# Attention and two MLPs: two plain units moved among the first Strassen products, splits and weight loads moved forward, weight sums moved back

**Profile.** The page is one execution under the profiler, slowest core; times in us unless marked ns, Lnnn a source line. Parts: engine busy times, 40 slices in busy tenths (PEclk is TensorE's granted clock), DMA queues, the critical chain, the costliest instruction groups (busy, mean ns, idle before and its releaser), DMA issues.

```text
span 1083.0 us, 18850 instructions
## 1 busy us (share of the span) xinstructions
PE 1059.8 (98%) x7196; PEld 1030.5 (95%) x7196; DVE 838.8 (77%) x1269; ACT 525.7 (49%) x863; POOL 118.3 (11%) x134
## 2 busy tenths in 40 slices
PE   8899989999999989999999999999999999999998
PEld 6788979999999989999999899999999999999998
DVE  6767698697698996958687799575798987768593
ACT  3545456565576744444444455242455544444441
POOL 0011241000024410000000251000125100000000
PEclk9999989999999999999999999999999999999999
DMA  8767636546258646161622453424468452525301
GB/s 215 215 193 202 199 125 182 151 132 181 98 173 279 201 136 230 58 207 53 204 77 74 155 188 122 164 97 173 141 214 261 146 190 88 205 88 187 105 30 44
DMA packets 91785, 167.41 MB, mean 155 GB/s; under 512 B 8656, under 2 KB 74192, under 8 KB 91184
## 3 DMA queue, kind: packets, MB, share of 16 engines
q1 hardware_dynamic: 87088, 149.42, 41.9%
q10 hardware_dynamic: 4608, 16.78, 4.8%
HBM read 103.25 MB, written 62.91 MB: 153 GB/s over the span
## 4 chain that ended last, share of the span: by engine, by line
PE 85%; DVE 10%; DMA 3%; issue 2%; ACT 1%; ACTq 0%; SPq 0%; DVEq 0%
PE ps L691 39%; PE ps L624 33%; PE ps L579 5%; PE ps L533 3%; PE ps L556 2%; DVE o L1049 2%; PE ps L545 2%; DMA w_raw<-in_w_up 2%; PE ps L563 1%; DVE s L1080 1%; DVE w_lo L1018 1%; DVE g L1087 1%; DVE o L1043 1%; DMA w_raw<-in_w_down 1%; DVE G L1057 0%
## 5 line engine op out<-in xcount | busy, mean ns | idle before, releaser
L691 PE MATMUL ps<-o,w_hi 128*128 128x384 f32 x1792 | 455.2, 334 | 4.1 <-issue 2.3
L624 PE MATMUL ps<-o,w_hi 128*128 128x384 f32 x1568 | 405.9, 340 | 5.8 <-DVE g L1007 2.8
L691 PEld LDWEIGHTS ps<-o,w_hi 128*128 128x128 f32 x1792 | 323.2, 188 | 5.7 <-issue 2.9
L691 PE MATMUL ps<-o,w_lo 128*128 128x384 f32 x896 | 299.3, 334 | 0.0
L624 PEld LDWEIGHTS ps<-o,w_hi 128*128 128x128 f32 x1568 | 284.0, 190 | 11.6 <-issue 6.6
L812 ACT CAST o<-G 128x768 fp32r<-128x768 f32 x224 | 186.2, 838 | 217.8 <-PE ps L691 174.1
L1049 DVE TENSOR_TENSOR o<-G,o 128x768 fp32r<-128x768 f32 x224 | 213.8, 969 | 98.0 <-ACT o L812 97.8
L624 PE MATMUL ps<-o,w_lo 128*128 128x384 f32 x784 | 264.1, 337 | 0.0
L691 PEld LDWEIGHTS ps<-o,w_lo 128*128 128x128 f32 x896 | 168.2, 188 | 0.0
L624 PEld LDWEIGHTS ps<-o,w_lo 128*128 128x128 f32 x784 | 148.8, 190 | 0.0
L1080 DVE TENSOR_TENSOR s<-s,ps 128x384 f32<-128x384 f32 x168 | 90.4, 550 | 57.2 <-PE ps L624 56.8
(11 more groups left out here) (70 smaller groups left out, 1026.6 us busy)
## 6 DMA issues: line engine op xcount, KB each, us to landing
g_dram<-g SPq DMA_DIRECT2D x256, 192.0 KB, 2.0
G<-g_dram SPq DMA_DIRECT2D x128, 384.0 KB, 4.5
qk<-in_qk_t SPq DMA_DIRECT2D x42, 330.0 KB
w_raw<-in_w_up ACTq DMA_DIRECT2D x16, 512.0 KB, 4.2
w_raw<-in_w_down ACTq DMA_DIRECT2D x16, 512.0 KB, 4.6
v_win<-in_v_w SPq DMA_DIRECT2D x42, 192.0 KB, 4.1
x<-d SPq DMA_DIRECT2D x16, 384.0 KB, 2.4
x<-x SPq DMA_DIRECT2D x4, 1536.0 KB, 6.8
```

The lines of the kernel that those rows point to most:

```text
L624: last = nc.tensor.matmul(ps[:, u_bank(J, op), 0:TH], wt, ot, start=(n == 0 and op in (1, 2, 5)), stop=(n == 5), skip_group_check=True)
L691: last = nc.tensor.matmul(ps[:, banks.start + e, 0:TH], wt, ot, start=(fresh and c == 0 and i == 0), stop=(c == CH - 1 and i == 2), skip_g ...
```

**Timings so far.**

| | us |
|---|---|
| median of 3 runs | 1083.67 |
| lowest, highest | 1083.59, 1086.41 |
| the profiled execution | 1084.84 |
| its span in the profile | 1083.0 |
| TensorE matmul busy | 1059.8 (98%) |
| VectorE busy | 838.8 (77%) |
| ScalarE busy | 525.7 (49%) |
| GpSimd busy | 118.3 (11%) |

**Reference program.**

```python
def _attn_ref(q, k, v, mem_k, mem_v):
    B, H, S, D = q.shape
    chunk, left_ctx, right_ctx = (32, 16, 8)
    ...
    for c in range(nc):
        ...
        k_full = np.concatenate([mem_k, k_ctx], axis=2)
        v_full = np.concatenate([mem_v, v_ctx], axis=2)
        scores = scale * np.matmul(q_c, k_full.transpose(0, 1, 3, 2))
        scores = scores - np.max(scores, axis=-1, keepdims=True)
        a = np.exp(scores)
        a = a / (np.sum(a, axis=-1, keepdims=True) + 1e-09)
        out[:, :, c_start:c_end] = np.matmul(a, v_full)
    return out

def _moe_ref(x, w_in, w_out):
    h = x @ w_in
    relu6 = np.clip(h + 3.0, 0.0, 6.0)
    g = h * relu6 / 6.0
    return g @ w_out

def _moe2_ref(x, w_in, w_out):
    h = x @ w_in
    g = np.maximum(0.01 * h, h)
    return g @ w_out

def reference(**kwargs):   # q, k, v: 4 x 8 x 768 x 64, 8 memory keys; x: 3072 x 512; w_in 512 x 2048; w_out 2048 x 512
    attn_out = _attn_ref(...)
    x = attn_out.transpose(0, 2, 1, 3).reshape(B * S, H * D)
    x = _moe_ref(x, moe_w_in, moe_w_out)
    return _moe2_ref(x, moe2_w_in, moe2_w_out)
```

**Modification.**

- Plain units 30 and 31 move from slots 50 and 53 to slots 57 and 58, behind the first and second product of batch 1. The other plain units stay. Units 28 to 31 use banks 0 and 1, their waits are set anew, and the operand in slot 5 moves to slot 4.
- Batch 1's operand splits 1, 2 and 6 move from slots 50, 52 and 54 to 45, 46 and 49 on ScalarE (one slot later on VectorE), and three of the Strassen sums of its rows (`make_t`) one or two slots forward. The splits of 5, 7, 3 and 4 stay.
- The splits of the first MLP's weight sums move from slots 19, 28, 37, 46, 55, 64, 73, 82 to 19, 26, 33, 40, 66, 73, 80, 87, and the loads of the raw weights from slots 4, 8, 18, 27, 36, 45, 54, 63 to 4, 8, 12, 27, 34, 44, 60, 72.
- At the start of the second MLP the splits of `w2` for chunks 0 and 1 and the loads of chunks 2 and 3 move from slots 0, 1, 5 and 6 of `up(1)` into the tail of `down(0)`. The sums of chunk 1 are split at slot 4 instead of 5 and 6, and the first gates wait for fewer of the stores.

```diff
--- before.py
+++ after.py
@@ -70,11 +70,23 @@
 PLAIN_BLK = {(0, 0): 11, (0, 1): 21, (1, 0): 12, (1, 1): 22}
 NP = len(PLAIN)
 ALONE_UNITS = {6: (None, 0), 7: (1, 2), 8: (3, 4), 9: (5, 6), 10: (7, 8), 11: (9, 10)}
-PLAIN_AT = {(8 * i) // 3: 11 + i for i in range(NP - 11)}
-SUM_LOADS = {4: 0, 8: 1, **{9 * c: c for c in range(2, CH)}}
-
-U_AT = [{jo: n for n, jo in enumerate(filter(None, (product(m, s) for s in range(U_SLOTS))))} for m in range(2)]
-U_BASE = (NP, NP + len(U_AT[0]))
+PLAIN_SLOTS = [(8 * i) // 3 for i in range(19)] + [57, 58]
+PLAIN_AT = {s: 11 + i for i, s in enumerate(PLAIN_SLOTS)}
+SUM_LOADS = {4: 0, 8: 1, 12: 2, 27: 3, 34: 4, 44: 5, 60: 6, 72: 7}
+SUM_AT = {19: 0, 26: 1, 33: 2, 40: 3, 66: 4, 73: 5, 80: 6, 87: 7}
+
+
+def u_order(m):
+
+    order = [("plain", k) for k in range(11)] if m == 0 else []
+    for s in range(U_SLOTS):
+        order += [product(m, s)] if product(m, s) else []
+        order += [("plain", PLAIN_AT[s])] if m == 0 and s in PLAIN_AT else []
+    return order
+
+
+U_AT = [{jo: n for n, jo in enumerate(u_order(m))} for m in range(2)]
+U_BASE = (0, len(U_AT[0]))
 G_AT = [{jb: n for n, jb in enumerate([(c, PLAIN_BLK[th, e]) for th, c, e in PLAIN if m == 0] +
                                       [(at(m, s, GATE[blk]), blk) for s in range(U_SLOTS) for blk in LEFT_BLOCKS
                                        if at(m, s, GATE[blk]) is not None])} for m in range(2)]
@@ -226,10 +238,16 @@
         def nth(m, J):
             return J - CH if m == 0 else NJ - CH + J
 
-        PLAIN_OPERANDS = ((C_, 2), (A_, 1), (D_, 3), (B_, 5))
+        PLAIN_OPERANDS = ((C_, 2), (A_, 1), (D_, 3), (B_, 4))
 
         def plain_free(op):
-            return {1: NP // 2, 2: NP // 2, 5: NP, 3: NP}.get(op)
+            return {1: NP // 2 - 1, 2: NP // 2 - 1, 3: NP - 1, 4: NP - 1}.get(op)
+
+        def plain_count(k):
+            return U_AT[0]["plain", k] + 1
+
+        def plain_bank(k):
+            return k % 4 if k < NP - 4 else k % 2
 
         def d_count(m, b, op, u):
             return m * ND + D_AT[b, op, u] + 1
@@ -323,18 +341,23 @@
             c, rest = divmod(s - offset, 7)
             return c if m == 1 and rest == 0 and 2 <= c < CH else None
 
-        def sum_chunk(m, s, offset):
-            c, rest = divmod(s - offset, 9)
-            return c if m == 0 and rest == 0 and 0 <= c < CH else None
+        def sum_chunk(m, s, lag):
+            return SUM_AT.get(s - lag) if m == 0 else None
 
         def next_chunk(s, offset):
             c, rest = divmod(s - 7 * (NJ - CH) - offset, 7)
             return c if rest == 0 and 0 <= c < CH else None
 
 
-        def split_at(s, offset):
+        SECOND_SPLITS = {45: 0, 46: 1, 49: 2}
+
+        def split_at(m, s, lag):
+            if m == 0 and s - lag in SECOND_SPLITS:
+                return 1, SECOND_SPLITS[s - lag]
             for b in range(1, NB + 1):
-                i, rest = divmod(s - 7 * CH * b - offset, 2)
+                if m == 0 and b == 1 and s - lag < 56:
+                    continue
+                i, rest = divmod(s - 7 * CH * b + 6 - lag, 2)
                 if rest == 0 and 0 <= i < 7:
                     return b, i
             return None
...
@@ -593,14 +616,14 @@
                     if J >= J0[m] + 3:
                         pe.wait_ge(gated, g_index(m, J - 3, 21) + 1)
                     elif m == 0:
-                        pe.wait_ge(gated, NP - 3 + J % 3)
+                        pe.wait_ge(gated, {2: NP - 5, 0: NP - 1, 1: NP}[J % 3])
                     else:
                         pe.wait_ge(*((d_summed[12], NB) if J < 2 else (d_snapped[5], NB)))
                 elif op == 2:
                     if J > J0[m]:
                         pe.wait_ge(summed[11], nth(m, J))
                     elif m == 0:
-                        pe.wait_ge(gated, NP)
+                        pe.wait_ge(gated, NP - 4)
                     else:
                         pe.wait_ge(d_snapped[5], NB)
                 elif op == 5:
@@ -751,11 +774,11 @@
                 nc.scalar.copy(o_hi[:, O_SLOT[op]], x_block(role)).then_inc(o_hi_ready, 1)
 
             def bend_plain(k):
-                act.wait_ge(u_done, k + 1)
+                act.wait_ge(u_done, plain_count(k))
                 if k >= 4:
                     act.wait_ge(g_stored[k % 4], 16 * (k // 4))
-                nc.scalar.activation(g[:, k % 4, :], ps[:, k % 4, 0:TH], ACT.Relu, bias=half[:], scale=1.0 / 6.0).then_inc(
-                    bent, 1)
+                nc.scalar.activation(g[:, k % 4, :], ps[:, plain_bank(k), 0:TH], ACT.Relu, bias=half[:],
+                                     scale=1.0 / 6.0).then_inc(bent, 1)
 
             def high_01(phase, c):
                 n = CH * phase + c
@@ -769,7 +792,7 @@
             def high_S(phase, c):
                 act.wait_ge(w_summed, 4 * (CH * phase + c + 1))
                 if phase == 0:
-                    act.wait_ge(u_done, NP // 2 + 2 * c + 2)
+                    act.wait_ge(u_done, plain_count(NP // 2 + 2 * c + 1))
                 elif phase == 2:
                     act.wait_ge(d_done, d_count(0, NB - 1, 5, UNITS_PER - 1))
                 elif phase % 2:
@@ -778,7 +801,7 @@
 
             def high_2(phase, c):
                 if phase == 2:
-                    act.wait_ge(d_done, ND)
+                    act.wait_ge(d_done, d_count(0, NB - 1, 4, c // 2))
                 elif phase % 2:
                     act.wait_ge(u_done, u_count(phase // 2, NJ - CH + c, 4))
                 nc.scalar.copy(w_hi[:, c, 2, :], w_raw[:, (CH * phase + c) % 2, 2, :]).then_inc(w2_hi, 1)
@@ -786,7 +809,7 @@
             def high_u(m, b, op):
                 if m == 0 and b == 1:
                     if plain_free(op):
-                        act.wait_ge(u_done, plain_free(op))
+                        act.wait_ge(u_done, plain_count(plain_free(op)))
                 elif b:
                     act.wait_ge(u_done, u_count(m, CH * b - 1, op))
                 else:
@@ -870,8 +893,8 @@
                             bend_plain(PLAIN_AT[s - 1])
                         if s in (0, 2):
                             high_plain(2 + s // 2)
-                    if split_at(s, -6):
-                        b, i = split_at(s, -6)
+                    if split_at(m, s, 0):
+                        b, i = split_at(m, s, 0)
                         if b < NB:
                             high_u(m, b, SEQ[i])
                         else:
@@ -881,10 +904,8 @@
                             evict_x(n)
                         for _, n in stages_at(s, 2, "S"):
                             exponentiate(n)
-                    if m == 1 and s < 2:
-                        high_2(2, s)
-                    if sum_chunk(m, s, 19) is not None:
-                        high_S(0, sum_chunk(m, s, 19))
+                    if sum_chunk(m, s, 0) is not None:
+                        high_S(0, sum_chunk(m, s, 0))
                     if own_chunk(m, s, -7) is not None:
                         high_01(2, own_chunk(m, s, -7))
                     if own_chunk(m, s, -4) is not None:
@@ -897,10 +918,8 @@
                         high_01(2 * m + 1, next_chunk(s, 6))
                     if next_chunk(s, 11) is not None:
                         high_S(2 * m + 1, next_chunk(s, 11))
-                    if m == 1 and s == 5:
+                    if m == 1 and s == 4:
                         high_S(2, 1)
-                    if m == 1 and s in (5, 6):
-                        load_raw(act, 2, s - 3)
                     c = own_chunk(m, s, 2)
                     if c is not None and c + 2 < CH:
                         load_raw(act, 2, c + 2)
@@ -935,7 +954,12 @@
                         if n - ND < 2:
                             high_01(2, n - ND)
                         if n - ND == 3:
+                            high_2(2, 0)
+                            high_2(2, 1)
                             high_S(2, 0)
+                        if n - ND == 5:
+                            load_raw(act, 2, 2)
+                            load_raw(act, 2, 3)
 
             FIRST_HIGH = {3: 0, 4: 1, 6: 2, 7: 3, 8: 4, 9: 5, 10: 6, 11: 7}
             act.wait_ge(half_set, 1)
...
@@ -1093,7 +1117,7 @@
                     dve.wait_ge(summed[blk], nth(m, J) + 1)
                     dve.wait_ge(g_stored[n % 4], 16 * (n // 4))
                     if J < 2:
-                        for held in (22, 12, 21):
+                        for held in ((22, 12), (12,), (12, 21), (21,))[n % 4]:
                             dve.wait_ge(y_stored[held], 16 * NB)
                     nc.vector.scalar_tensor_tensor(out=tile, in0=h, scalar=0.01, in1=h, op0=ALU.mult,
                                                    op1=ALU.max).then_inc(gated, 1)
@@ -1119,22 +1143,22 @@
                             centre(n)
                         for _, n in stages_at(s, 3, "S"):
                             normalise(n)
-                    if split_at(s, -5):
```

(24 more changed lines are left out.)

**Effect.** Change in run time: -0.69%.

The changed kernel takes 1078.37 us (median of 8 runs, 1074.28 to 1080.31), the kernel before 1083.72 us in the same comparison (8 runs, 1081.38 to 1086.42). The ratio is 0.9931 with a 95% interval from 0.9913 to 0.9949, that is 5.5 to 9.4 us less; the two medians alone differ by 5.35 us. The kernel is faster. The profiled execution of the changed kernel took 1080.31 us, the slowest of its eight, and its span is 1078.5 us.

A forecast was written before the change was run, and what follows sets the result against it. The prediction took TensorE to set the time nearly everywhere except at two seams, where it waits and the clock drops. Gains of 3.5 and 5.5 us gave 1083.7 - 3.5 - 5.5 = 1074.7 us; predicted 1074.5 us, range 1070 to 1079.5.

The forecast's parts named there:

- 5.5 us at the seam where batch 1's Strassen products begin: First seam: 9.0 us of cost less 3.5 us expected to stay, counted as 5.5 us gained.
- 3.5 us at the seam where the second MLP begins: Second seam: 2.2 us wait and 3.9 us cost should close almost entirely, counted as 3.5 us gained.
- counted on to fill TensorE: First seam: two plain units moved among batch 1's products were to fill TensorE while VectorE works on.
- some 2 us of waiting should stay: First seam: VectorE's about 33 us against TensorE's 31 us leaves some 2 us waiting at the first turned probabilities.
- 1.5 us of the clock: First seam: part of the lower clock's loss, say 1.5 us of about 5.2 us, stays with the remaining wait.
- The 9.0 us: First seam's whole cost before the change: 3.8 us of TensorE waiting plus 5.2 us for the lower clock.
- the two splits and the load go out some 7 us earlier, which is more than the wait: Second seam: issue before the last down units end, some 7 us earlier, covers TensorE's 2.2 us wait for snap1.
- unlikely other side: Both seams: packed weight sums cost 12 us, ScalarE blocking on the fourth load 5; 1088 us; slower given 0.04.

**Why the prediction was right in the sum and wrong in both its terms.**

The forecast was 1074.5 us, faster, from two terms: 5.5 us at the seam where batch 1's Strassen products begin, 3.5 us at the seam where the second MLP begins. Measured were 1078.37 us (median) and a ratio of 0.9931 [0.9913, 0.9949], about 7.5 us less. The direction was right. The terms were not: the first seam gave 7.87 us and the second nothing. That their sum came near is luck in part, since the first was 2.4 us too small and the second 3.5 us too large.

**The main cause of the outcome** is that VectorE and ScalarE, each working through its program in order, now have batch 1's first operand splits (each operand is split into a high part by ScalarE and a low part by VectorE) done before TensorE asks for them, because the splits stand earlier and because the weight sums, urgent to nobody, stand outside the seam. Between the last mix ahead of it and the first long run of products the kernel took 84.35 us before and 76.48 us after, while all that follows took 870.88 us in both. Both parts are needed. With the splits alone put back the stretch took 81.54 us, with TensorE waiting 3.2 us for the split of operand 1. With the weight sums alone put back it took 84.55 us, all of the gain gone (ratio to before 1.0016 [0.9997, 1.0036]). The two plain units that moved among the products, which the forecast had counted on to fill TensorE, are not the cause: with them back ahead of the products it took 76.87 us.

**Why the weight sums weigh so much.** They cost in two ways, and two runs took them apart. With the sums back, ScalarE stood idle 3.71 us in its order before the split of chunk 4's sums, which no product needs for another 33 slots. Behind it stood an operand split and snap1 (ScalarE's copy of a chunk's first product out of its bank), for which TensorE waited 2.2 us. With the split of chunk 4 and the later ones moved behind the seam the stretch fell from 84.55 to 80.14 us. The other 3.7 us come through VectorE: a split of 1.22 us, and three subtractions beside GpSimd's sums that took 1.21, 1.49 and 1.49 us instead of 0.95. They add 2.5 us ahead of the first score maximum, TensorE waited 2.4 us for it instead of 0.3, and the lower clock behind that wait cost 1.7 us. With chunk 4's split in the seam, but its sums done long before and GpSimd all but idle (0.82 us from 142 to 146 us, nothing in the 4 us before), the same subtractions took 0.95 us again and the stretch 77.76 us, only 1.3 us over the changed kernel. The Trainium skill, SBUF — State Buffer, section "SBUF: two separate sides", has it that a VectorE operation with two SBUF inputs and a GpSimd operation that reads SBUF shut each other out of a shared pair of ports for a whole instruction. The trace agrees: these subtractions read two SBUF operands, and in the kernel before GpSimd's sums took 1.32 to 1.46 us beside them against 0.74 us elsewhere.

**Wrong at the first seam: "some 2 us of waiting should stay", and with it 1.5 us of the clock.** This came from comparing loads over 40 us: 33 us of VectorE work against 31 us of TensorE's. VectorE was in fact busy 36.65 of 40 us, and TensorE waited only 0.3 us; the clock stayed at 1.00. A total over a stretch does not say how much of it is due before TensorE's next product. The estimate also took out only the two splits of 1.2 us and left out what GpSimd's sums cost beside them, on VectorE and in ScalarE's order. The term was mis-sized by 7.9 - 5.5 = 2.4 us. The 9.0 us that the forecast had for this seam's whole cost were a little high in turn: with 0.34 us of waiting left the stretch is 7.87 us shorter, so it held about 8.2 us. About 0.5 us was counted twice, since TensorE was idle for 1.0 us between 144 and 148 us while the clock was 0.50.

**Wrong at the second seam: "the two splits and the load go out some 7 us earlier, which is more than the wait".** For the load that was meant, the third chunk's, this held roughly: it went out at 601.85 us instead of 611.93 (5.7 us earlier against the work around it), and the wait of 2.2 us that it had caused, for the second chunk's snap1, is gone. A new wait of 2.9 us for the first chunk's snap1 took its place, with 1.7 us of lower clock. The step that failed is that only the third chunk's load was followed. The fourth load was moved with it, ahead of the first chunk's snap1, and its issue waits until GpSimd has summed chunk 1, which ended at 605.68 us. The forecast named this (ScalarE blocking on the fourth load) as a part of its unlikely other side, at a cost of 1 us over before; every profile with the load in that place shows the wait, at no cost over before (870.88 us in both). With the fourth load issued at slot 4 of the second MLP instead, behind snap1, and nothing else changed, the kernel took 1074.53 us (ratio to before 0.9905 [0.9882, 0.9928]) and the part from the second half of the first MLP's attention to the end 866.86 instead of 870.88 us. Of these 4.0 us 1.9 are waiting that is gone. The rest is mostly clock, which fell behind the same wait in some executions and not in others: two kernels that kept the wait and the full clock took 868.84 and 869.19 us. So about 2 us lay there for certain and up to 4 us with the clock, against the 3.5 us forecast.

**Not shown to be from the change:** the profiled execution's first 131.14 us were 3.37 us longer than before's, with a clock of 0.94 in its first 60 us and 2.71 us of waiting behind a weight load that landed late. Four other kernels with the same code up to that point took 127.33 to 129.60 us. A difference of two single spans (4.5 us) would have understated the change, which the ratio puts at about 7.5 us; the cuts at common events did not.

**What to carry to other kernels.**

An engine works through its program in order, and an item that nobody needs yet can hold what is needed now when it waits itself: before moving a load or a split forward, list what it waits for and what stands right behind it. Move such items to where their producer is done, not only to where their own engine has time. And judge a rescheduling by cutting both traces at events that they share, and look whether a wait at the same line is still the same wait: here one snap1's wait went and another's came. The part of a change that is named first may be the one that does next to nothing.

**What was not expected of the hardware.**

The same wait of 2.9 us at the second seam was not always followed by the lower clock. In the changed kernel the granted clock averaged 0.90 over the 10 us around it and 0.93 over the next ten, but in the kernel with chunk 4's split alone in the seam it stayed at 1.00, and likewise with the sums back up to chunk 3. From the table of stretches of the former (columns as above):

```profile
600.00:605.00 5.00, 3.17 (x19) 2.84 (x17) 2.17 (x3) 0.84 (x1) 3.57 (x4) 1.00 0.37 105
605.00:610.00 5.00, 3.95 (x23) 3.98 (x24) 3.33 (x4) 3.54 (x6) 0.02 (x1) 1.00 0.48 158
610.00:615.00 5.00, 5.00 (x31) 5.00 (x30) 3.66 (x7) 1.20 (x2) 3.94 (x4) 1.00 0.76 266
```

The part to the end took 868.84 and 869.19 us in these two, against 870.36 to 871.67 us in the kernels whose clock fell after the same wait. Between 215 and 590 us and between 630 and 1070 us the clock is 1.00 and TensorE's idle time agrees within 0.2 us in the traces compared (the changed kernel, these two and the one with all weight sums back). These kernels differ from each other in nothing at this seam, only earlier in the first MLP, and there is one profile of each. So the clock alone can make some 2 us here, and a wait of 2.9 us has no fixed price. Why it falls in one execution and not in another is left open.
